# A top-1 expert layer between attention and an MLP: token column outside in the one-hots, slot loop in rounds, overflow loops behind one test

## What was changed

`block_row`, `in_block`, `block_token` and `scale_piece` are laid out with the token column outside and the block (or piece) inside. The operands that hold one value for each token are therefore read with a step of zero in the innermost dimension, and `block_scale` is written in the order of its memory; before, it was written with the token column innermost, a step of 126 elements. TensorE's loop over 14 turns (one entry turn, 13 slots) becomes 5 rounds of 3 turns, and a round is entered only if the next kind is that of a used slot; the list of kinds is filled up with "unused". On SyncE, ScalarE and VectorE the loop over the 5 overflow slots is entered only if there is at least one.

```diff
 SLOTS = E + OVER
+ROUND = 3
+ROUNDS = (SLOTS + 1 + ROUND - 1) // ROUND
 BLOCKS = (SLOTS + 1) * TPS
...
         start_i = sb(ctx, "start_i", [1, SLOTS], I32)
-        kinds_i = sb(ctx, "kinds_i", [1, SLOTS], I32)
+        kinds_i = sb(ctx, "kinds_i", [1, ROUND * ROUNDS], I32)
         w_hi = sb(ctx, "w_hi", [P, RING, WCOLS], F32R)
...
         column_no = sb(early, "column_no", [P, P, NT], F16)
-        block_row = sb(early, "block_row", [P, BLOCKS, NT], F16)
+        block_row = sb(early, "block_row", [P, NT, BLOCKS], F16)
         token_no = sb(early, "token_no", [P, NT], F16)
...
         place_onehot = sb(early, "place_onehot", [P, P, NT], F16)
-        in_block = sb(early, "in_block", [P, BLOCKS, NT], F16)
-        block_token = sb(early, "block_token", [P, BLOCKS, NT], F16)
-        scale_piece = sb(early, "scale_piece", [P, PIECES, NT], BF16)
+        in_block = sb(early, "in_block", [P, NT, BLOCKS], F16)
+        block_token = sb(early, "block_token", [P, NT, BLOCKS], F16)
+        scale_piece = sb(early, "scale_piece", [P, NT, PIECES], BF16)
         block_scale = sb(early, "block_scale", [P, NT, PIECES, BLOCKS], BF16)
...
                 slot_weights(slot)
-            with sp.Fori(0, OVER) as n:
-                with sp.If(n < used):
-                    slot_weights(n + E)
+            with sp.If(used > 0):
+                with sp.Fori(0, OVER) as n:
+                    with sp.If(n < used):
+                        slot_weights(n + E)
...
                                 allow_small_or_imprecise_dtypes=True))
-            step(nc.gpsimd.iota(block_row[:, :, :], [[P, BLOCKS], [0, NT]], base=0, channel_multiplier=0,
+            step(nc.gpsimd.iota(block_row[:, :, :], [[0, NT], [P, BLOCKS]], base=0, channel_multiplier=0,
                                 allow_small_or_imprecise_dtypes=True))
             step(nc.gpsimd.iota(token_ids[:, :], [[P, NT]], base=0, channel_multiplier=1))
+            step(nc.gpsimd.memset(kinds_i[:, :], UNUSED))
             step(nc.gpsimd.memset(not_first[:, :, :], 1.0))
...
                 for t in range(NT):
-                    last = nc.tensor.matmul(source_ps[:, 0:BLOCKS], place_onehot[:, :, t], block_token[:, :, t],
+                    last = nc.tensor.matmul(source_ps[:, 0:BLOCKS], place_onehot[:, :, t], block_token[:, t, :],
                                             start=(t == 0), stop=(t == NT - 1))
...
                 p2(0)
-                pe.reg_load(next_kind, kinds_i[0:1, bass.ds(turn % SLOTS, 1)])
+                pe.reg_load(next_kind, kinds_i[0:1, bass.ds(turn, 1)])
                 p1(2)
...
-            pe.reg_mov(next_kind, ENTRY)
-            with pe.Fori(0, SLOTS + 1) as turn:
+            def one_turn(turn):
                 pe.reg_mov(kind, next_kind)
...
                     pe.reg_load(next_kind, kinds_i[0:1, 0:1])
+
+            pe.reg_mov(next_kind, ENTRY)
+            with pe.Fori(0, ROUNDS) as turns:
+                with pe.If_lt(next_kind, UNUSED):
+                    with pe.Fori(0, ROUND) as n_turn:
+                        one_turn(turns * ROUND + n_turn)
             used = overflow_slots(pe)
...
                 slot_parts(slot)
-            with act.Fori(0, OVER) as n:
-                with act.If(n < used):
-                    slot_parts(n + E)
+            with act.If(used > 0):
+                with act.Fori(0, OVER) as n:
+                    with act.If(n < used):
+                        slot_parts(n + E)
...
             step(V.tensor_tensor(in_block[:, :, :], block_row[:, :, :],
-                                 block_of[:, :].unsqueeze(1).to_broadcast([P, BLOCKS, NT]), ALU.is_equal))
+                                 block_of[:, :].unsqueeze(2).to_broadcast([P, NT, BLOCKS]), ALU.is_equal))
             V.tensor_tensor(block_token[:, :, :], in_block[:, :, :],
-                            token_no[:, :].unsqueeze(1).to_broadcast([P, BLOCKS, NT]), ALU.mult
+                            token_no[:, :].unsqueeze(2).to_broadcast([P, NT, BLOCKS]), ALU.mult
                             ).then_inc(block_tokens, 1)
...
                             ).then_inc(half_sources_ready, 1)
-            step(V.tensor_copy(scale_piece[:, 0, :], R["scale"][:, :]))
-            step(V.tensor_tensor(R["rest"][:, :], R["scale"][:, :], scale_piece[:, 0, :], ALU.subtract))
-            step(V.tensor_copy(scale_piece[:, 1, :], R["rest"][:, :]))
-            step(V.tensor_tensor(R["rest"][:, :], R["rest"][:, :], scale_piece[:, 1, :], ALU.subtract))
-            step(V.tensor_copy(scale_piece[:, 2, :], R["rest"][:, :]))
-            V.tensor_tensor(block_scale[:, :, :, :].rearrange("p t c b -> p c b t"),
-                            in_block[:, :, :].bitcast(BF16).unsqueeze(1).to_broadcast([P, PIECES, BLOCKS, NT]),
-                            scale_piece[:, :, :].unsqueeze(2).to_broadcast([P, PIECES, BLOCKS, NT]), ALU.mult
+            step(V.tensor_copy(scale_piece[:, :, 0], R["scale"][:, :]))
+            step(V.tensor_tensor(R["rest"][:, :], R["scale"][:, :], scale_piece[:, :, 0], ALU.subtract))
+            step(V.tensor_copy(scale_piece[:, :, 1], R["rest"][:, :]))
+            step(V.tensor_tensor(R["rest"][:, :], R["rest"][:, :], scale_piece[:, :, 1], ALU.subtract))
+            step(V.tensor_copy(scale_piece[:, :, 2], R["rest"][:, :]))
+            V.tensor_tensor(block_scale[:, :, :, :],
+                            in_block[:, :, :].bitcast(BF16).unsqueeze(2).to_broadcast([P, NT, PIECES, BLOCKS]),
+                            scale_piece[:, :, :].unsqueeze(3).to_broadcast([P, NT, PIECES, BLOCKS]), ALU.mult
                             ).then_inc(block_scales, 1)
...
                                         ALU.mult, ALU.add))
-            V.tensor_copy(kinds_i[:, :], SL["kind"][0:1, :]).then_inc(sizes_ready, 1)
+            V.tensor_copy(kinds_i[:, 0:SLOTS], SL["kind"][0:1, :]).then_inc(sizes_ready, 1)
             for j in range(TPS):
...
                 slot_parts(slot)
-            with dve.Fori(0, OVER) as n:
-                with dve.If(n < used):
-                    slot_parts(n + E)
+            with dve.If(used > 0):
+                with dve.Fori(0, OVER) as n:
+                    with dve.If(n < used):
+                        slot_parts(n + E)
```

## The computation

```python
# attention: B, H, S, D = 4, 8, 576, 64; heads 0-3: the last 32 keys; heads 4-7: every 4th of the last 128
scores = np.where(masks, q @ k.T / sqrt(D), -1e9)
attn = softmax(scores) @ v
x = attn.transpose(0, 2, 1, 3).reshape(2304, 512)

# one expert of 8 for each token: w1 [8, 512, 1024], w2 [8, 1024, 512]
logits = x @ w_gate
e_idx = np.argmax(logits, axis=1)
gate_w = softmax(logits)[np.arange(N), e_idx]
eom = 1.0 / (1.0 + np.exp(-(x @ w_output_gate)))
for e in range(E):
    mask = e_idx == e
    h = np.maximum(x[mask] @ w1[e], 0.0)
    out[mask] = gate_w[mask, None] * eom[mask, e, None] * (h @ w2[e])

# MLP: w_in [512, 2048], w_out [2048, 512]
h = out @ w_in
g = np.maximum(h, 0.0) + np.log1p(np.exp(-np.abs(h)))
return g @ w_out
```

## The kernel as it stood

| | before |
|---|---|
| time, median of 3 | 826.28 us |
| profiled execution: own time / span | 831.0 us / 829.2 us |
| PE (TensorE matmul) busy | 764.2 us (92%) |
| DVE (VectorE) busy | 451.8 us (54%) |
| ACT (ScalarE) busy | 398.7 us (48%) |
| POOL (GpSimd) busy | 240.2 us (29%) |
| chain that ended last | PE 86%, DVE 7%, issue 2%, DMA 2% |

### Profiler output for the unedited kernel

How to read it: one execution, slowest core, us unless ns; L and a number is a source line. 1 busy time by engine, 2 the same in 40 slices (tenths; PEclk the granted TensorE clock), 3 DMA queues, 4 the chain that set the end, 5 groups by cost and what they waited for, 6 DMA issues and landing times.

```text
span 829.2 us, 14116 instructions
## 1 busy us (share of the span) xinstructions
PE 764.2 (92%) x4658; PEld 689.3 (83%) x4659; DVE 451.8 (54%) x910; ACT 398.7 (48%) x1014; POOL 240.2 (29%) x217
## 2 busy tenths in 40 slices
PE   4999996179999999999679999999999999999996
PEld 3667665179999999999679999999989999999995
DVE  7885986974665677767463343334343334334332
ACT  3895894024554556655463353344335335335332
POOL 6220220643675568877830010010001001001001
PEclk9999998579999999999989999999999999999998
DMA  9657302154564566775400000000000000000000
GB/s 253 169 163 267 129 0 115 48 183 139 186 206 140 181 194 214 230 218 179 127 27 1 1 38 0 0 25 13 0 0 38 0 0 38 0 0 38 0 0 38
DMA packets 27258, 74.55 MB, mean 90 GB/s; under 512 B 4112, under 2 KB 12320, under 8 KB 26720
## 3 DMA queue, kind: packets, MB, share of 16 engines
q1 hardware_dynamic: 20624, 53.52, 20.3%
q0 software_dynamic: 5744, 16.02, 6.3%
q10 hardware_dynamic: 864, 4.72, 1.4%
HBM read 64.79 MB, written 9.45 MB: 90 GB/s over the span
## 4 chain that ended last, share of the span: by engine, by line
PE 86%; DVE 7%; issue 2%; DMA 2%; ACT 1%; SPq 1%; DVEq 0%; POOL 0%; ACTq 0%
PE bank L616 12%; PE bank L618 12%; PE bank L617 12%; PE bank L640 8%; PE bank L642 8%; PE bank L638 8%; PE bank L631 4%; PE bank L629 4%; PE bank L630 4%; PE bank L495 4%; PE bank L519 2%; PE bank L532 2%; PE bank L505 2%; DMA v_sb<-vw 2%; PE bank L602 1%
## 5 line engine op out<-in xcount | busy, mean ns | idle before, releaser
L1226 DVE SCALAR_TENSOR_TENSOR g_sb<-bank,soft 128x384 f32<-128x384 f32 x96 | 53.5, 557 | 235.8 <-ACT soft L898 235.8
L894 ACT ACTIVATE soft<-bank 128x384 f32<-128x384 f32 x96 | 47.2, 492 | 209.3 <-PE bank L618 209.3
L467 POOL DMA_INDIRECT out<-y_sb,out_rows_i x18 | 17.5, 970 | 383.4 <-ACT y_sb L905 379.8
L1089 DVE TENSOR_TENSOR w_lo<-raw,w_hi 128x1024 fp32r<-128x1024 f32 x68 | 93.8, 1380 | 51.3 <-ACT w_hi L815 46.3
L616 PE MATMUL bank<-x_parts,w_hi 128*128 (+1 forms) x352 | 111.5, 317 | 2.9 <-issue 1.5
L618 PE MATMUL bank<-x_parts,w_lo 128*128 (+1 forms) x352 | 110.8, 315 | 0.0
L617 PE MATMUL bank<-x_parts,w_hi 128*128 (+1 forms) x352 | 110.8, 315 | 0.0
L815 ACT ACTIVATE w_hi<-raw 128x1024 fp32r<-128x1024 f32 x68 | 71.8, 1058 | 50.5 <-PE bank L631 48.4
L629 PE MATMUL bank<-h_hi,w_hi 128*128 128x384 f32 (+3 forms) x256 | 80.7, 315 | 1.9 <-DVE h_lo L1109 1.9
L402 POOL TENSOR_SCALAR xs_sb<-landing,row_scale 128x256 f32<-128x256 f32 x48 | 62.2, 1304 | 65.1 <-PE bank L602 65.1
L752 ACT ACTIVATE probs<-bank,neg_max 96x128 f32<-96x128 f32 x192 | 67.3, 365 | 24.7 <-DVE neg_max L940 24.6
(11 more groups left out here) (200 smaller groups left out, 1791.7 us busy)
## 6 DMA issues: line engine op xcount, KB each, us to landing
raw<-we SPq DMA_DIRECT2D x64, 512.0 KB
x_tokens<-x_sb ACTq DMA_DIRECT2D x6, 768.0 KB, 5.1
v_sb<-vw SPq DMA_DIRECT2D x4, 1024.0 KB, 13.0
raw_m<-wm POOLq DMA_DIRECT2D x8, 512.0 KB, 5.0
raw<-wm SPq DMA_DIRECT2D x8, 512.0 KB
q_sb<-qT SPq DMA_DIRECT2D x4, 768.0 KB, 8.4
k_sb<-kT SPq DMA_DIRECT2D x8, 384.0 KB, 10.4
v_sb<-vw SPq DMA_DIRECT2D x4, 512.0 KB, 5.3
```

Source lines behind the costliest of these rows:

```text
L1089: nc.vector.tensor_tensor(w_lo[:, r, :], raw[:, r, :], w_hi[:, r, :].bitcast(F32), ALU.subtract).then_inc(w_lo_done, 1)
```

## Expected

TensorE, almost never idle from the expert stage on, was taken as the bound, with gains only in routing and the passage to the MLP: 826.3 - 6.6 - 3.5 = 816.2, less 0.4 for chances, 815.8 us; range 811.0 to 820.5.

## Timing with the edit

Change in run time: -1.4%.

The changed kernel takes 814.66 us (median of 4 runs, 813.36 to 815.07) against 826.31 us before; the ratio is 0.9856, 95% interval 0.9839 to 0.9873, a gain of 11.65 us. The forecast was 815.8 us.

The account below looks back on a forecast made before the run.

Parts of the forecast that it names:

- The rate of the scale one-hots: Routing stage: `block_scale` in the new order would run at 1.1 ns an element, taking 2.6 us instead of 9.97.
- How far it passed through: Routing stage: the net gain of 6.6 us, 8.6 at the faster rate, should all reach the start of the experts.
- TensorE's own five unused turns lie under the same wait: Passage from experts to last MLP: TensorE's five unused turns, now two tests, were taken as hidden under its 11.8 us wait.
- The reading behind that step: Passage: VectorE's sequencer walks through five unused overflow turns near the wait's end, 5.2 us from the first to `x_parts`.
- The size of that part: Passage: one test replacing VectorE's 5.2 us walk leaves perhaps 1.7 us for fetching code, so 3.5 us gained.
- The added loop level costs some tenths of a us between slots.: Expert stage, TensorE's loop: nine used turns fill three rounds exactly; the extra level costs some tenths of a us.
- The way to the slower side: Expert stage: TensorE waits for code at nine turns, 1.5 us each, losing 13.5 us; about 830 us; chance of slower 0.02.
- The gathers: Routing stage: gathers of the first rows on GpSimd can follow, their sources being queued before `block_scale` starts; no size given.

## Review

### Why the prediction was right

The change gained 11.65 us (826.31 to 814.66 us) where 10.5 was forecast, and there are two causes. One VectorE instruction of the routing stage, which builds the scale one-hots, fell from 9.97 to 2.52 us on the path; and TensorE no longer walks through five unused turns of its slot loop, 2.03 us each, between the experts and the MLP. The first was forecast nearly to the digit. The second was forecast at 3.5 us and gained 4.6 us by itself, but the forecast named the wrong engine: 3.1 us of it came with TensorE's loop changed alone, nothing with the loops of ScalarE and VectorE changed alone. That the sum came out so near is in this part luck.

- **The rate of the scale one-hots.** The forecast took 1.1 ns an element from two float32 rows of the routing stage, hence 2.6 us; measured 2.52 us. It held because an operand with an innermost step of zero does not run at the rate of two contiguous 16-bit operands: the two small one-hot instructions went from 0.55 to 0.94 and 0.95 us, as the sum had it (0.4 us each). The Trainium skill, "VectorE: DVE Perf Modes", in its walkthrough of the 2x_1P mode, wants 16-bit data with a step of plus or minus 1 for two results a cycle; by that rule, the trace agrees, 0.55 us with such steps and 0.94 us without.
- **How far it passed through.** Forecast 6.6 us, measured 6.94 us from the expert one-hot to the first expert matmul, in two traces alike (31.8 to 24.9 us). The remaining 0.3 us are TensorE's block sums, 1.31 us where they took 1.66, with an operand that now lies contiguous. With the layouts alone the kernel took 821.37 us against 826.71.
- **The step that failed: "TensorE's own five unused turns lie under the same wait".** They did not lie under it, they ended it. With the tests before the overflow loops alone the time stayed at 826.87 us against 826.71, with TensorE's rounds alone it fell to 823.63, and with five unused turns more it rose to 838.23 us (826.95 before on that chip), the wait from 9.90 to 20.05 us. The traces of two kernels with the same loop on TensorE show a wait of 9.9 us that no other engine ends; the split was finished 3.2 us before its end in one (overflow loops as before) and 5.3 us in the other (with the tests). TensorE's own compares fill the wait, 0.20 us each; the view of waits leaves them out and says issue.
- **The reading behind that step.** The forecast took 5.2 us from the first of VectorE's five unused turns to its split. The step at 413.06 us was not the first; the chain has the walk begin 2 us earlier (DVEq: VectorE's sequencer):

```profile
411.00 0.04 DVEq L1204
...
414.08 0.69 DVEq L1205
```

By 413.06 us four of the five turns were over, at 0.54 us each. What followed was one turn and steps of about 0.7 us that otherwise take 0.04 to 0.07 us. From 411 to 424 us the sequencers of ScalarE, VectorE and TensorE all had such slow steps, in this trace and in no other; why is open. TensorE's compares had ended at 415.9 us here too, 2.9 us before the first part of the split was done, so that even in this trace the walks of the other two engines held TensorE up by an estimated 2 us at most (415.9 us and the usual 1.0 us behind the loop, against the first matmul at 418.83 us).

- **The size of that part.** The forecast had 3.5 us, as 5.2 us of walk less 1.7 us left for a fetch of code. Neither term held: a walk on ScalarE or VectorE costs 1.9 or 2.1 us (a wait of 5.13 or 5.34 us with one of them put back, against 3.20), and the test in its place leaves nothing that can be seen, 3.20 us of wait with it and 3.19 us with the overflow code taken out. In the traces the usual wait of 9.9 us fell to 5.3 us by TensorE's rounds and to 3.2 us by the tests, 6.7 us in all, less 1.1 us given back in the experts; in timed runs the loops gained 4.6 us. The rest of the difference is within the spread of the attention stage, whose end differed by up to 4.6 us from trace to trace, and of the clock.
- **"The added loop level costs some tenths of a us between slots."** Right: 1.1 us in the expert stage, at the two boundaries between rounds. With rounds of nine turns, so that no boundary lies between used slots, the expert stage fell from 236.83 to 235.79 us and the kernel to 812.44 us; with a test before every turn it grew to 239.20 us. The way to the slower side, 1.5 us at each of nine turns, asked for three times as much as a boundary costs (0.49 us), and at every turn.
- **The gathers.** They could follow, and for a reason the forecast had not seen: they had been held up by the very instruction that became short (last section).

### What to carry to other kernels

Write a small tensor in the order of its memory even where an operand must then be broadcast innermost: a step of zero took 0.94 us here where contiguous operands took 0.55 us. A further operand read in steps of 36 bytes raised 2.52 to 4.17 us, and a write in steps of 252 bytes took 9.97 us. Unused turns of a loop with a many-way choice are not free, and the view of waits calls them issue of the engine that runs them; ask the trace for the lines of the loop to see them. Skip them with one test, and put it where it is not passed between used turns. When two engines arrive late at the same wait, the trace names one of them only; taking away either alone shows which is last, and here the three tests were worth nothing until TensorE's turns were gone.

### What the runs showed of the hardware

An unused turn, which is six compares and their jumps, a register move and the loop's own branch, costs TensorE 2.03 us. In the trace each of the six compares takes 0.20 us and the next begins 0.26 us after it, 1.6 us for the six; the end of the turn takes the rest. The loop's branch took 0.21 us where it jumped back and 0.08 us where it fell through, and ScalarE's compares in its walk took 0.05 us. The Trainium skill, "Advanced Engine Details and Errata", Control Flow Timing, gives about 108 ns for a compare-and-branch; by that six would be an estimated 0.65 us, less than half of what the trace has. The measurement decides. The Trainium skill, "Runtime: NRT & Kernel Launch", Instruction fetch mechanics, says that a taken branch out of the loaded window of code has to wait for a fetch; each compare here jumps over a long body, but all 26 of them in the wait of one trace took 0.20 to 0.21 us, so none shows such a wait by itself. What makes them dear on TensorE is open.

GpSimd's second gather lasts as long as VectorE's long instruction beside it. The timeline of GpSimd, first before the change and then after it:

```profile
150.52 1.16 POOL L421 DMA_INDIRECT first_xs<-x_tokens,source_i  x1 [24.87 <-DVE source_i L1072]
151.98 9.18 POOL L421 DMA_INDIRECT first_xs<-x_tokens,source_i  x1 [0.30 <-issue]
161.47 0.96 POOL L421 DMA_INDIRECT first_xs<-x_tokens,source_i  x1 [0.31 <-issue]
```

```profile
148.31 1.16 POOL L425 DMA_INDIRECT first_xs<-x_tokens,source_i  x1 [25.29 <-DVE source_i L1082]
149.78 2.24 POOL L425 DMA_INDIRECT first_xs<-x_tokens,source_i  x1 [0.30 <-issue]
```

The second gather, else 0.96 us, ends 0.4 us after the scale one-hots of 9.97 us (161.16 against 160.81) and 0.8 us after those of 2.52 us (152.02 against 151.18); with those of 4.17 us it took 3.82 us and ended 0.8 us after them. The Trainium skill, "SBUF — State Buffer", Who interferes with whom, says that a VectorE instruction with two SBUF inputs contends with a GpSimd instruction that reads SBUF, over a port pair that is an exclusive lock; by that rule, the traces agree, 9.18 us and 2.24 us, as far as times can show it. The same section reports that a tensor_tensor did not stall a DMA of GpSimd; here one did, and the measurement decides. The gather was not on the path before the change either: VectorE comes to the scaling of the gathered rows without idle time in both traces.

The granted clock after the same wait of 3.20 us was 0.57 in one kernel and 1.00 in another, and was worth 1.6 us of the MLP. Differences of one or two microseconds in this kernel are therefore read from the stage that changed, not from the total.
